# One transfer a chunk, 4 KB input pieces, and a scan stage with fewer, larger operations

### Which function is being tuned?

```python
a_base = 1.0 / (1.0 + np.exp(-a_param))
sig_r = 1.0 / (1.0 + np.exp(-r_gate))
sig_i = 1.0 / (1.0 + np.exp(-i_gate))
log_a = c * sig_r * np.log(np.clip(a_base, 1e-06, 1.0 - 1e-06))[None, None, :]   # c = 8
a_t = np.exp(log_a)
norm = np.sqrt(np.maximum(1.0 - a_t * a_t, 1e-06))
x_gated = norm * sig_i * x
for t in range(S):
    h = a_t[:, t] * h + x_gated[:, t]
    y[:, t] = h
...
logits = x @ w_gate          # x is y here, 10112 rows of 256
```

### Which lines change?

- A transfer of 512 KB now gives partition p four tokens that follow each other (4 KB from one place in memory) where it gave it four tokens 128 apart (four pieces of 1 KB). The turn on TensorE writes its 128 columns 4 apart in PSUM, which restores the order of tokens.
- The two halves of the channels lie in neighbouring PSUM banks, and one ScalarE tanh or square handles both (1024 elements a partition for 512). The exponential stays split in two.
- VectorE's pass over the squares (subtract one, take the minimum with -1e-6) is gone: the square root computes sqrt(0.25 - 0.25 a*a) with a bias, and the product that makes the scan's input takes the maximum with 0.0005 in the same instruction.
- TensorE turns the first half of chunk s+1 during chunk s, between row groups two and three of chunk s-1, and waits for each of the three inputs by itself.
- A chunk's rows go to memory in one transfer with pieces of 1 KB, where two transfers moved pieces of 512 bytes.
- The last chunk's square root, input, scan and rows are done in two parts (4 tiles, then 3), in 5 row groups.
- The small constants are loaded from ScalarE's queue and no longer ahead of the inputs on SyncE's. New semaphores, the constant 0.25 and the split of the gate's weights on both sides of the identity are left out of the diff below.

```diff
@@ -20,6 +20,7 @@
+LEAST_NORM = 0.5e-3
...
@@ -194,8 +196,9 @@
         gx_sb = parts["gx"].rearrange("p (b h c) -> p b h c", b=2, h=HB)
         h_sb = parts["h"].rearrange("p (h c) -> p h c", h=HB)
         th_i = parts["th"].rearrange("p (b c) -> p b c", b=2)
-        th_r = [xrow[:, :, :].rearrange("p s d -> p (s d)")[:, 0:LW], yout[:, :, :].rearrange("p s d -> p (s d)")]
         rowbuf = w2room[:, 0:CHUNK * HB * RW].rearrange("p (t h c) -> p t h c", h=HB, c=RW)
+        row_logits = [rowbuf[:, :, 0, 0:E], rowbuf[:, :, 1, P:RW]]
+        stored_rows = w2room[:, 0:CHUNK * HB * RW].rearrange("p (t c) -> p t c", c=HB * RW)[:, :, E:E + D]
 
 
         fold_from = [w1st[:, :, :].rearrange("p h f -> p (h f)").rearrange("p (c d) -> p c d", d=D), w2st[:, :, :]]
...
@@ -401,29 +409,21 @@
             def load_rows(s, par, tiles):
                 for j, n in loads(tiles):
                     if not (isinstance(s, int) and s == 0):
 
                         sp.wait_ge(x_T, units_before(s) - 2 * HB + HB * (j + 1))
-                    for k, a in enumerate((r_f, i_f, x_f)):
+                    for k, (a, loaded) in enumerate(((r_f, r_loaded), (i_f, i_loaded), (x_f, x_loaded))):
                         sp.dma_start(rows_in[:, j, k, 0:n, :],
-                                     a[ds(s * CW + j * LW, n * P), :].rearrange("(t p) d -> p t d", p=P)
-                                     ).then_inc(rows_loaded[j], 16)
+                                     a[ds(s * CW + j * LW, n * P), :].rearrange("(p t) d -> p t d", p=P)
+                                     ).then_inc(loaded[j], 16)
...
@@ -494,10 +494,12 @@
                                base=-1, pattern=[[1, P]], channel_multiplier=-1).then_inc(tri_made, 1)
 
             def store_rows(s, tiles):
-                for hf in range(HB):
-                    pool.wait_ge(row_copied, GROUPS * s + GROUPS // HB * (hf + 1) + 2)
-                    pool.dma_start(h_rows[ds(s * CW, tiles * P), hf * P:(hf + 1) * P].rearrange(
-                        "(t p) c -> p t c", p=P), rowbuf[:, 0:tiles, hf, 0:P]).then_inc(rows_stored[hf], 16)
+                if isinstance(s, int) and s == NS - 1:
+                    pool.wait_ge(row_copied, GROUPS * s + len(LAST_GROUPS) + 2)
+                else:
+                    pool.wait_ge(row_copied, GROUPS * (s + 1) + 2)
+                pool.dma_start(h_rows[ds(s * CW, tiles * P), :].rearrange("(t p) c -> p t c", p=P),
+                               stored_rows[:, 0:tiles, :]).then_inc(rows_stored, 16)
 
             def stage(s, par, tiles):
                 if not (isinstance(s, int) and s == 0):
...
@@ -616,7 +617,13 @@
         @block.scalar
         def _(act):
-            act.wait_ge(consts_dma, 64)
+            act.dma_start(ap_sb[:, 0, :], a_param.rearrange("(h p) -> p h", p=P),
+                          allow_slow_non_contiguous=True).then_inc(consts_dma, 16)
+            act.dma_start(turn_gate[:, 0, 0:E], moe_w_gate[0:P, :]).then_inc(consts_dma, 16)
+            act.dma_start(turn_gate[:, 1, P:P + E], moe_w_gate[P:D, :]).then_inc(consts_dma, 16)
+            act.dma_start(emb[:, :], moe2_expert_emb).then_inc(consts_dma, 16)
+            act.dma_start(tau[:, 0:1], moe2_tau.partition_broadcast(P)).then_inc(consts_dma, 16)
+            act.wait_ge(consts_dma, 80)
 
             act.activation(ap_sb[:, 1, :], ap_sb[:, 0, :], ACT.Exp, scale=-1.0).then_inc(act_step, 1)
             act.activation(emb2[:, :], emb[:, :], ACT.Square, accum_out=embs[:, 0:1]).then_inc(act_step, 1)
...
@@ -624,34 +631,40 @@
             act.activation(ap_sb[:, 3, :], ap_sb[:, 2, :], ACT.Ln).then_inc(act_step, 1)
             act.wait_ge(const_step, 2)
 
+            banks = ps.rearrange("p (b c) -> p b c", c=512)
+
             def half(s, par, j, n):
                 c0, w = j * LW, n * P
-                u = lambda hf: units_before(s) + j * HB + hf
-
+                u = units_before(s) + j * HB
+                decay = a_sb[:, par, :, c0:c0 + w]
+
+                act.wait_ge(r_T, u + HB)
+                act.activation(decay, banks[:, 0:2, 0:w], ACT.Tanh, scale=0.5).then_inc(r_free, HB)
+                act.wait_ge(i_T, u + HB)
+                act.wait_ge(x_free, u + HB)
+                act.activation(th_i[:, :, 0:w], banks[:, 2:4, 0:w], ACT.Tanh, scale=0.5).then_inc(i_free, HB)
+                act.wait_ge(r_free, u + 2 * HB)
                 for hf in range(HB):
-                    act.wait_ge(r_T, u(hf) + 1)
-                    act.activation(th_r[hf][:, 0:w], bank(3 * hf)[:, 0:w], ACT.Tanh, scale=0.5).then_inc(r_free, 1)
-                    act.wait_ge(i_T, u(hf) + 1)
-                    act.wait_ge(x_free, u(hf) + 1)
-                    act.activation(th_i[:, hf, 0:w], bank(3 * hf + 1)[:, 0:w], ACT.Tanh, scale=0.5
-                                   ).then_inc(i_free, 1)
-                    act.wait_ge(r_free, u(hf) + 3)
-                    act.activation(a_sb[:, par, hf, c0:c0 + w], th_r[hf][:, 0:w], ACT.Exp,
+                    act.activation(decay[:, hf, :], decay[:, hf, :], ACT.Exp,
                                    bias=ap_sb[:, 4, hf:hf + 1], scale=ap_sb[:, 4, hf:hf + 1]).then_inc(decay_done, 1)
-                for hf in range(HB):
-                    act.wait_ge(decay_done, u(hf) + 1)
-                    act.activation(q_sb[:, par, hf, c0:c0 + w], a_sb[:, par, hf, c0:c0 + w], ACT.Square
-                                   ).then_inc(square_done, 1)
+                act.wait_ge(decay_done, u + HB)
+                act.activation(q_sb[:, par, :, c0:c0 + w], decay, ACT.Square).then_inc(square_done, 1)
+
+            def root(par, c0, w, squares):
+                act.wait_ge(square_done, squares)
+                act.activation(q_sb[:, par, :, c0:c0 + w], q_sb[:, par, :, c0:c0 + w], ACT.Sqrt,
+                               bias=quarter[:, 0:1], scale=-0.25).then_inc(n_done, 1)
 
             def stage(s, par, tiles):
                 if not (isinstance(s, int) and s == 0):
                     act.wait_ge(scan_done, 2 * s)
                 for j, n in loads(tiles):
                     half(s, par, j, n)
-                w = tiles * P
-                act.wait_ge(q_done, 2 * (s + 1))
-                act.activation(q_sb[:, par, :, 0:w], q_sb[:, par, :, 0:w], ACT.Sqrt, scale=-0.25
-                               ).then_inc(n_done, 1)
+                if isinstance(s, int) and s == NS - 1:
+                    for j, n in loads(tiles):
+                        root(par, j * LW, n * P, CHUNK // LOAD * s + j + 1)
+                else:
+                    root(par, 0, CW, CHUNK // LOAD * (s + 1))
 
             chunks(act, stage)
             act.wait_ge(act_step, 3)
...
@@ -824,17 +837,18 @@
             pe.wait_ge(tri_made, 4)
             pe.wait_ge(consts_ready, 1)
 
-            def turn_inputs(s, j, n, hf):
-                if hf == 0:
-                    k = 1 if isinstance(s, int) and s == 0 else s + 1
-                    pe.wait_ge(rows_loaded[j], 48 * k)
-                u = units_before(s) + j * HB + hf
-                for a, (free, done) in enumerate(((r_free, r_T), (i_free, i_T), (x_free, x_T))):
-                    pe.wait_ge(free, u + 1)
-                    for t in range(n):
-                        mm = pe.transpose(bank(3 * hf + a)[:, t * P:(t + 1) * P],
-                                          rows_in[:, j, a, t, hf * P:(hf + 1) * P], ident[:, :])
-                    mm.then_inc(done, 1)
+            def turn_inputs(s, j, n):
+                k = 1 if isinstance(s, int) and s == 0 else s + 1
+                u = units_before(s) + j * HB
+                for a, (loaded, free, done) in enumerate(((r_loaded, r_free, r_T), (i_loaded, i_free, i_T),
+                                                          (x_loaded, x_free, x_T))):
+                    pe.wait_ge(loaded[j], 16 * k)
+                    for hf in range(HB):
+                        pe.wait_ge(free, u + hf + 1)
+                        turned = bank(2 * a + hf)[:, 0:n * P].rearrange("c (p t) -> c t p", t=n)
+                        for t in range(n):
+                            mm = pe.transpose(turned[:, t, :], rows_in[:, j, a, t, hf * P:(hf + 1) * P], ident[:, :])
+                        mm.then_inc(done, 1)
 
             ones4 = onesb[:, :].unsqueeze(1).to_broadcast([P, 4, P])
...
@@ -855,14 +869,26 @@
                     mm.then_inc(row_T, 1)
 
             def stage(s, par, tiles):
-                for j, n in loads(tiles):
-                    for hf in range(HB):
-                        turn_inputs(s, j, n, hf)
+                (j0, n0), (j1, n1) = loads(tiles)
+                if isinstance(s, int) and s == 0:
+                    turn_inputs(s, j0, n0)
+                turn_inputs(s, j1, n1)
                 if not (isinstance(s, int) and s == 0):
-                    rows_and_logits(s - 1, CHUNK, 0, GROUPS)
+                    rows_and_logits(s - 1, CHUNK, 0, 2)
+                if not (isinstance(s, int) and s == NS - 1):
```

(126 more changed lines are left out.)

### Where does the old version spend its time?

How to read it: one execution, slowest core, us unless ns; L and a number is a source line. 1 busy time by engine, 2 the same in 40 slices (tenths; PEclk the granted TensorE clock), 3 DMA queues, 4 the chain that set the end, 5 groups by cost and what they waited for, 6 DMA issues and landing times.

```text
span 1360.7 us, 28183 instructions
## 1 busy us (share of the span) xinstructions
PE 1251.6 (92%) x9337; PEld 1172.4 (86%) x9339; DVE 806.6 (59%) x2130; ACT 738.8 (54%) x1364; POOL 383.2 (28%) x531
## 2 busy tenths in 40 slices
PE   4777688976999999999999998899999999999997
PEld 4766567853999999999999997899999999999996
DVE  6889877777566566656666667444355434335332
ACT  7988636651566576757676675343344434334332
POOL 0111100001544444444444432122222222222222
PEclk9898866669999999999999999899999999999999
DMA  7888522201222222222232211722133313111111
GB/s 234 266 283 265 176 90 69 88 32 50 66 90 71 79 71 75 75 75 75 71 108 78 75 43 49 208 61 93 46 96 105 93 61 107 43 46 38 45 40 46
DMA packets 81197, 128.58 MB, mean 94 GB/s; under 512 B 7910, under 2 KB 64111, under 8 KB 81104
## 3 DMA queue, kind: packets, MB, share of 16 engines
q1 hardware_dynamic: 62448, 74.10, 17.5%
q0 software_dynamic: 18384, 53.02, 12.3%
q10 hardware_dynamic: 272, 0.26, 0.1%
HBM read 94.09 MB, written 35.10 MB: 95 GB/s over the span
## 4 chain that ended last, share of the span: by engine, by line
PE 79%; DVE 8%; issue 3%; DMA 2%; ACT 1%; SPq 0%; POOL 0%; DVEq 0%; POOLq 0%; ACTq 0%
PE ps L1018 12%; PE ps L1022 11%; PE ps L1019 11%; PE ps L1057 11%; PE ps L1041 6%; PE ps L1043 6%; PE ps L1042 6%; PE ps L1056 5%; PE ps L1004 3%; PE ps L911 3%; DVE arena L1349 2%; PE ps L898 2%; PE ps L852 1%; PE ps L844 1%; PE ps L835 1%
## 5 line engine op out<-in xcount | busy, mean ns | idle before, releaser
L1018 PE MATMUL ps<-xTh,w1h 128*128 128x256 f32 x1312 | 376.3, 287 | 4.9 <-issue 3.4
L1022 PE MATMUL ps<-xTl,w1h 128*128 128x256 f32 x1312 | 372.9, 284 | 0.2 <-DVE xTl L1569 0.2
L1019 PE MATMUL ps<-xTh,w1l 128*128 128x256 f32 x1312 | 372.7, 284 | 0.0
L1684 DVE SCALAR_TENSOR_TENSOR hidl<-ps,hidh 128x512 fp32r<-128x512 f32 x328 | 225.7, 691 | 227.4 <-ACT hidh L711 226.1
L711 ACT ACTIVATE hidh<-ps 128x512 fp32r<-128x512 f32 x328 | 195.0, 596 | 246.2 <-PE ps L1022 246.2
L1018 PEld LDWEIGHTS ps<-xTh,w1h 128*128 128x128 f32 x1312 | 252.4, 192 | 5.9 <-issue 3.8
L1019 PEld LDWEIGHTS ps<-xTh,w1l 128*128 128x128 f32 x1312 | 252.7, 193 | 1.7
L1022 PEld LDWEIGHTS ps<-xTl,w1h 128*128 128x128 f32 x1312 | 252.9, 193 | 0.6 <-DVE xTl L1569 0.6
L1057 PE MATMUL ps<-w2hl,hidh 128*128 128x512 f32 x672 | 239.0, 399 | 1.4 <-DVE hidl L1684 1.4
L1041 PE MATMUL ps<-w2hl,hidh 128*128 128x264 f32 x640 | 185.1, 289 | 0.0
L1043 PE MATMUL ps<-w2hl,hidl 128*128 128x264 f32 x640 | 182.1, 284 | 0.0
(11 more groups left out here) (309 smaller groups left out, 2049.8 us busy)
## 6 DMA issues: line engine op xcount, KB each, us to landing
w1st<-in_moe_w_dram SPq DMA_DIRECT2D x20, 1024.0 KB, 5.2
w2room<-in_moe_w_dram SPq DMA_DIRECT2D x19, 1024.0 KB, 5.8
xrow<-y_rows POOLq DMA_DIRECT2D x43, 258.0 KB, 3.1
arena<-in_r_gate_dram SPq DMA_DIRECT2D x19, 512.0 KB, 4.5
arena<-in_i_gate_dram SPq DMA_DIRECT2D x19, 512.0 KB, 5.5
arena<-in_x_dram SPq DMA_DIRECT2D x19, 512.0 KB, 6.3
h_rows<-w2room POOLq DMA_DIRECT2D x18, 512.0 KB, 4.2
y_rows<-arena SPq DMA_DIRECT2D x7, 258.0 KB, 7.0
```

The costliest lines, as they stand in the source:

```text
L1018: pe.matmul(o, wh, xTh[:, hf, :], start=(hf == 0), stop=False)
L1019: pe.matmul(o, wl, xTh[:, hf, :], start=False, stop=False)
L1022: mm = pe.matmul(o, wh, xTl[:, hf, :], start=False, stop=(hf == HB - 1))
L1684: dve.scalar_tensor_tensor(out=hidl[:, 2 * fp:2 * fp + 2, :].rearrange("p c t -> p (c t)"), in0=bank(fp), scalar=0.0, in1=hidh[:, 2 * fp:2 ...
```

### How long did it take before?

| | before |
|---|---|
| median of 3 executions | 1358.64 us (1358.34 to 1363.31) |
| the profiled execution, its own time | 1362.19 us |
| its span in the profile | 1360.7 us |
| TensorE, VectorE, ScalarE busy, whole span | 92%, 59%, 54% |
| DMA queue q1 (SyncE's), packets and MB | 62448, 74.10 |
| DMA queue q0 (GpSimd's), packets and MB | 18384, 53.02 |

### What happened to the run time?

Run time went up by 0.89%.

| | before | after |
|---|---|---|
| median of 6 executions | 1358.74 us (1358.16 to 1363.31) | 1371.93 us (1368.71 to 1569.79) |
| the profiled execution, its own time | 1362.19 us | 1369.85 us |
| its span in the profile | 1360.7 us | 1368.4 us |
| DMA queue q1, packets and MB | 62448, 74.10 | 39088, 74.08 |

The change makes the kernel slower: the ratio is 1.0089, with a 95% interval of 1.0074 to 1.0105. Two executions, one of the six of after (1569.79 us at a mean granted clock of 0.728) and one of the four of the last experiment (1431.35 us at 0.814), were disturbed, and the ratios leave them out. The two profiled executions differ by 7.7 us, less than the medians (13.2 us), because the one of before is near the upper end of its executions and the one of after near the lower end of its own.

A forecast was written before the change was run, and what follows sets the result against it. No single engine bounds the scan stage; each waits a little for another. Chunks 11 us, tail 2 and head 1 sum to 14 us, less 1 to 2 us for waiting: 1346 us, 1337 to 1355 us in 8 of 10 cases.

The forecast's parts named there:

- the early turn counted as a help: Scan stage: next inputs are in PSUM when ScalarE ends its square root; 1 to 2 us off for VectorE waiting.
- The rival that was named: TensorE's turn delays VectorE's copies over 1.5 us a chunk, or routing clocks lower: about 1366 us; slower by over 0.5%: 0.05.
- The head: Start of the scan stage, where VectorE's constants hold the first gates: perhaps 1 us gained.
- A chunk was forecast at 14.2 us: Scan stage: a chunk falls from 15.4 to about 14.2 us; nine chunks at 1.2 us give 11 us.
- 12.5 us of work on ScalarE: Scan chunk: the ScalarE work that stays after the change, about 12.5 us by the stretch's shares.
- 1.7 us of gaps for table loads and hand-overs: Scan chunk: table-load and hand-over gaps, put at 1.7 us, beside the engines' work.
- VectorE's two passes of 685 ns: Scan chunk: two passes taken from VectorE, 1.37 us a chunk.
- The tail: From last scan input to last logits: in two parts, root not behind VectorE's copies, it ends 2 us sooner.
- ScalarE's merged operations: Scan chunk: six operations fewer save their fixed part, 0.16 us each, about 1.0 us a chunk.
- the reordering's price: Scan stage: 1 to 2 us taken off the gain for VectorE waiting on row groups behind the early turn.

The follow-up runs named there:

- the last experiment: Only the early turn of the next chunk's first half was added to the kernel before; 1370.73 us, ratio to before 1.0081.

### Why was the prediction wrong?

The main cause of the outcome is the early turn of the next chunk's first half between row groups two and three. With it alone added to the kernel before, the time rose from 1359.62 to 1370.73 us; with it alone taken out of the changed kernel, the time fell from 1371.93 to 1353.60 us (ratios to before of 1.0089 and 0.9971). The second cause is the move of the constants' loads to ScalarE's queue, 4 to 5 us. The rest of the change, with both undone, made the kernel 10.0 us faster (1349.65 for 1359.62 us; 9.1 us by the ratio of 0.9933).

**The step that failed: the early turn counted as a help.** The prediction said that it has the next inputs in PSUM when ScalarE ends its square root, and took off 1 to 2 us in all for VectorE waiting behind it. Measured, it costs 15 to 18 us in the changed kernel: 18.3 us by the medians and 0.0118 of 1359 us by the ratios when it is taken out, and 14.7 us when it is put behind all six row groups (1357.20 us), which gives TensorE the same order of work. So the place between the groups is what costs; whether another early place would help was not tried. Two things work together:

- TensorE takes its work in a fixed order. Placed there, the turn makes one block of the row groups and the turns, and then TensorE stands still until VectorE has gated the first half: 2.85 us in the first slow chunk and 4.1 to 5.1 us in the four behind it. After the one of 4.80 us the granted clock is the lower of its two levels, 1.2 GHz (0.50 from 128 to 132 us), where the kernel without the early turn, whose pauses in a chunk are 0.71, 1.15 and 1.88 us, keeps 2.4 GHz (1.00 from 106 to 152 us).
- At 1.2 GHz row groups one and two take 2.93 us for 1.56 us, and the next 24 transposes, which run partly at it, 3.34 us for 2.78 us, all of it ahead of row group three. That group starts 7.63 us after the pause for 5.01 us in a fast chunk, and VectorE waits 3.01 us for it, for 0.81 us. It comes late to the next gate, and TensorE's next pause is long again. In this profile the loop ran at 14.1 to 14.6 us a chunk for three chunks, fell into this state and did not leave it.

The Trainium skill, "TensorE: Matmul & The Clock Gate", section "HAM oscillation — how this bites in real kernels", describes a loop whose waits make TensorE fall back to the lower clock in each round, so that the price is paid each time. By that rule the low clock here should return every chunk and go when the pause is filled; the traces agree from the fourth chunk on, with 0.78 in the changed kernel in 106 to 152 us and 0.96 with ten products in the pause whose results nobody reads. The first three chunks, at 2.4 GHz for most of the time, had pauses of 2.0 to 3.2 us instead.

How the loss divides between clock and order is best seen by the chunk. With the pause filled, the five chunks that stayed at 2.4 GHz (0.98 to 1.00 in their slices) took 14.3 us in the mean. The changed kernel's slow chunks took 16.1 to 17.1 us, and the kernel without the early turn 14.0 us a chunk. So the place costs some 0.3 us a chunk as long as the clock holds, and 1 to 3 us more when it falls ahead of row group three: the two such chunks with the pause filled took 15.5 and 15.6 us. Of the whole time the filled pause gave back only 8.8 us (1363.17 for 1371.93 us). The products have a price of their own: the first chunk took 17.61 us with them, for 14.14 us. Why the clock holds for some chunks is not shown: without the early turn it also fell once, to 0.63 from 68 to 72 us, behind pauses of at most 1.9 us. There that chunk took 15.07 us, about 1 us more than the others.

**The rival that was named was partly right.** It said that the turn between the row groups delays VectorE's copies by over 1.5 us a chunk, and gave 1366 us. The delay was about 2 us in five of eight chunks and the time 1371.93 us. It failed on two points. It blamed the writes with gaps in PSUM as well, and those cost nothing that can be seen: 24 transposes took 2.78 us with gaps at 2.4 GHz, 0.116 us each, and 32 took 3.66 us without gaps in the kernel before, 0.114 us each. And it placed the low clock in the routing, not in the scan stage. The kernel before, at a granted clock of 1.00:

```profile
116.60 3.66 PE L835 MATMUL ps<-ident,arena 128*128 128x128 f32 x32
```

**The head: forecast a gain of 1 us, measured a loss of 3.8 us.** The prediction named VectorE's constants as what holds the first gates, but not the loads that these start from. ScalarE's first operation needs all five. Its row in the kernel after, and in the one with both parts undone:

```profile
11.22 0.20 ACT L628 ACTIVATE ap_sb<-ap_sb 128x2 f32<-128x2 f32 x1 [6.17 <-DMA tau<-in_moe_tau_dram]
```

```profile
5.85 0.20 ACT L628 ACTIVATE ap_sb<-ap_sb 128x2 f32<-128x2 f32 x1 [3.46 <-DMA tau<-in_moe_tau_dram]
```

The last constant was issued at 3.34 us and was there only near 11.2 us, since the six 512 KB input transfers were in the same 16 DMA engines by then; ahead of them it was there by 5.85 us. VectorE's chain of constants starts behind ScalarE's first operation, at 11.46 us, and the first gate comes behind that chain. With the constants ahead again the first scan input starts at 23.44 us, 1.6 us sooner than in the kernel before, so the forecast gain was there and the move hid it. The Trainium skill, "DMA: Bandwidth & Descriptors", section "Queues, rings and completion order", says that the rings of SyncE and ScalarE sit on the same 16 engines, which take turns between them by packet. The constants are small but in many pieces, 720 packets in the profile with 0.02 MB together. By that rule each of them may have to wait while a packet of the inputs, of some 4 KB, is moved. The trace agrees: from 6 to 10 us the 16 engines took 400 packets from ScalarE's queue and 385 from SyncE's, about one for one.

**What held, in part by luck.** A chunk was forecast at 14.2 us; the first three took 14.14 to 14.60 us, and with the early turn undone the mean is 14.03 us. But the forecast added 12.5 us of work on ScalarE and 1.7 us of gaps for table loads and hand-overs. Without the early turn ScalarE is busy for 43.92 of 46 us, which is 13.4 us a chunk and leaves 0.6 us of gaps; its table loads are in that busy time, as they are in the 40.34 us that the forecast started from. The work was put 0.9 us too low and the gaps 1.1 us too high, and the two nearly cancel. The granted clock of that stretch also rose, from 0.89 in the kernel before to 1.00, which was not in the forecast; how much of the 10 us comes from it, from VectorE's two passes of 685 ns that are gone, and from the larger pieces was not measured apart. The DMA share fell from 0.85 to 0.73. The tail was forecast 2 us shorter and measured 1.0 us shorter. In the kernel without an early turn it holds a new wait of 1.56 us, the copy of the last chunk's rows behind the single store of the chunk before:

```profile
159.06 1.09 DVE L1316 COPY w2room<-ps 128x408 f32<-128x408 f32 x2 [1.56 <-DMA h_rows<-w2room]
```

**A term that was sized too large: ScalarE's merged operations.** The forecast read 0.16 us saved for each of six operations a chunk from durations. But an operation starts before the one ahead of it ends. ScalarE's timeline of before (two tanh of 512 elements, then the exponential), and of after (one tanh of 1024 elements, then the next):

```profile
72.16 0.59 ACT L633 ACTIVATE yout<-ps 128x512 f32<-128x512 f32 x1
72.64 0.60 ACT L636 ACTIVATE arena<-ps 128x512 f32<-128x512 f32 x1
73.11 0.82 ACT L639 ACTIVATE arena<-yout,ap_sb 128x512 f32<-128x512 f32 x1
```

```profile
71.79 1.02 ACT L642 ACTIVATE arena<-ps 128x1024 f32<-128x1024 f32 x1
72.71 1.03 ACT L645 ACTIVATE arena<-ps 128x1024 f32<-128x1024 f32 x1
```

From start to start, two of the old take 0.95 us and one of the new 0.92 us. A merged tanh saves 0.03 us in this place, not 0.16 us. The square root with its bias takes 2004 ns where it took 1910 ns before, a small loss that was not foreseen:

```profile
L655 ACT ACTIVATE arena<-arena,quarter 128x2048 f32<-128x2048 f32 x3 | 6.0, 2004 | 0.0
```

The Trainium skill, "ScalarE: Activation LUTs", section "What ACT_TABLE_LOAD costs", says that a pointer operand such as this bias adds about 93 ns; by that the square root should be that much longer, and the trace agrees, with 94 ns.

So of the 14 us forecast for everything but the reordering's price, 9 to 10 us are there once the turn and the constants are back in their places; it was these two parts that turned the result.

### What carries over to other kernels?

Before moving work forward on an engine that takes its instructions in order, write down where it pauses in a round of the loop, before and after: the moved work leaves a hole behind and stands ahead of something. On TensorE the hole costs twice here, since after one pause of 4.1 to 5.2 us a chunk it worked at 1.2 GHz for a while, and the same work spread between pauses of at most 1.9 us ran at 2.4 GHz but for one short fall. Small loads that everything waits for go ahead of the large ones in time, and another queue does not replace that.

### What did the runs show of the hardware?

- The loop has two regimes. With the same code and data, three chunks ran at 14.1 to 14.6 us and the next five at 16.1 to 17.1 us. In the slow one the work of VectorE and ScalarE did not set the time: with the merged operations and with the old ones alike it ran near 16.9 us a chunk (16.96 and 16.98 us).
- In the kernel before, pauses of like length ended at either clock: after 2.97 us of idle time TensorE's slice from 60 to 64 us had a granted clock of 0.50, and after 2.96 us the slice from 92 to 96 us had 1.00. Its mean was 0.89. With nothing but the early turn added, the pauses were 4.4 to 5.2 us from the second chunk on and the mean was 0.78.
- The low clock costs more where its work stands on the path between VectorE's operations. With the early turn out of its place, the four chunks behind the first in which the clock fell took 15.0 to 15.5 us, in three kernels, for 13.5 to 14.2 us of the others. In the changed kernel the slow chunks took 16.1 to 17.1 us, for 14.1 to 14.6 us.
- Small loads on a second queue went by their number of packets: 400 of theirs and 385 of the large inputs' in the same 4 us, so 720 packets with 0.02 MB were done only near 11 us.
- With input pieces of 4 KB in place of 1 KB (and one store a chunk in place of two) the DMA engines' busy share is about a seventh lower at the same rate (0.85 to 0.73 at 268 and 265 GB/s). No run has this part alone, so what time it brings is not shown.
